# Retention, routed experts and a dense layer on one core: where tables, weights and last products are placed

**Trace summary.** How to read it: one execution, slowest core, us unless ns; L and a number is a source line. 1 busy time by engine, 2 the same in 40 slices (tenths; PEclk the granted TensorE clock), 3 DMA queues, 4 the chain that set the end, 5 groups by cost and what they waited for, 6 DMA issues and landing times.

```text
span 542.0 us, 9236 instructions
## 1 busy us (share of the span) xinstructions
PE 509.1 (94%) x3340; PEld 444.6 (82%) x3340; DVE 306.2 (56%) x586; ACT 239.9 (44%) x431; POOL 101.3 (19%) x95
## 2 busy tenths in 40 slices
PE   4978887999999999999899999999999999999993
PEld 3857666999999999999778888888888888888882
DVE  2785866686877767867563534454343535444320
ACT  1323522665675665666643434353333435343220
POOL 3314332140430412403381000021000003000002
PEclk9997987999999999999999999999999999999997
DMA  8999941947638557476385232234322235200002
GB/s 299 306 213 350 274 174 36 341 136 281 205 134 299 190 185 261 162 259 231 113 143 91 79 119 114 77 117 128 145 77 77 79 119 192 78 1 0 1 0 77
DMA packets 20796, 83.51 MB, mean 154 GB/s; under 512 B 6334, under 2 KB 6590, under 8 KB 13600
## 3 DMA queue, kind: packets, MB, share of 16 engines
q1 hardware_dynamic: 16560, 76.04, 43.0%
q0 software_dynamic: 3248, 6.69, 3.3%
q10 hardware_dynamic: 960, 0.39, 0.3%
HBM read 78.00 MB, written 6.35 MB: 156 GB/s over the span
## 4 chain that ended last, share of the span: by engine, by line
PE 88%; DVE 4%; DMA 3%; issue 3%; POOL 1%; POOLq 0%; ACT 0%; DVEq 0%
PE up_ps L960 14%; PE up_ps L962 14%; PE up_ps L961 14%; PE acc_ps L967 10%; PE acc_ps L961 8%; PE acc_ps L960 8%; PE acc_ps L962 8%; PE acc_ps L968 5%; DMA tile_in<-qkv 2%; PE sc_ps L824 2%; PE y_ps L861 1%; PE tp_ps L954 1%; DMA ct<-consts 1%; PE y_ps L838 1%; PE st_ps L853 1%
## 5 line engine op out<-in xcount | busy, mean ns | idle before, releaser
L671 DVE TENSOR_TENSOR w_lo<-stage,w_hi 128x1024 fp32r<-128x1024 f32 x112 | 142.9, 1282 | 0.1
L504 ACT CAST w_hi<-stage 128x1024 fp32r<-128x1024 f32 x112 | 115.8, 1041 | 0.0
L803 DVE TENSOR_TENSOR act_out<-up_ps,act_out 128x512 f32<-128x512 f32 x48 | 33.2, 692 | 143.5 <-ACT act_out L576 143.5
L576 ACT ACTIVATE act_out<-up_ps 128x512 f32<-128x512 f32 x48 | 28.7, 598 | 159.7 <-PE up_ps L962 159.7
L967 PE MATMUL acc_ps<-h_two,w_hi 128*128 128x432 f32 x256 | 82.5, 374 | 0.0
L960 PE MATMUL up_ps<-mid_hi,w_lo 128*128 128x512 f32 x192 | 75.8, 395 | 2.3 <-issue 1.9
L962 PE MATMUL up_ps<-mid_hi,w_hi 128*128 128x512 f32 x192 | 75.7, 394 | 0.0
L961 PE MATMUL up_ps<-mid_lo,w_hi 128*128 128x512 f32 x192 | 75.7, 394 | 0.0
L961 PE MATMUL acc_ps<-w_lo,h_two 128*128 128x512 f32 x192 | 75.3, 392 | 0.0
L960 PE MATMUL acc_ps<-w_hi,h_two 128*128 128x512 f32 x192 | 74.9, 390 | 0.0
L960 PE MATMUL up_ps<-x_two,w_lo 128*128 128x216 f32 x256 | 72.0, 281 | 2.9 <-DVE x_two L748 2.9
(11 more groups left out here) (126 smaller groups left out, 706.7 us busy)
## 6 DMA issues: line engine op xcount, KB each, us to landing
stage<-experts SPq DMA_DIRECT2D x32, 1024.0 KB, 5.7
stage<-dense SPq DMA_DIRECT2D x24, 1024.0 KB, 4.8
tile_in<-qkv SPq DMA_DIRECT2D x24, 512.0 KB, 10.0
token_rows<-x_wt SPq DMA_DIRECT2D x12, 256.0 KB, 11.5
out_sb<-decay SPq DMA_DIRECT2D x4, 256.0 KB, 7.9
act_out<-decay SPq DMA_DIRECT2D x2, 256.0 KB, 7.1
rows<-token_rows,pick POOLq DMA_INDIRECT x18, 5.8
ct<-consts ACTq DMA_DIRECT2D x1, 240.5 KB, 5.9
```

Of the source, the lines that this page charges most:

```text
L504: nc.scalar.copy(w_hi[:, ring, :, :], src).then_inc(hi_done, 1)
L576: nc.scalar.activation(act_out[:, g % 2, :], up_ps[:, g % 2, :], ACT.Sigmoid).then_inc(sig_done, 1)
L671: nc.vector.tensor_tensor(w_lo[:, ring, :, :], src, w_hi[:, ring, :, :].bitcast(F32), ALU.subtract).then_inc(lo_done, 1)
L803: nc.vector.tensor_tensor(act_out[:, g % 2, :], up_ps[:, g % 2, :], act_out[:, g % 2, :], ALU.mult).then_inc(silu_done, 1)
```

**Timings so far.**

| | before |
|---|---|
| median of 3 runs | 540.06 us |
| the profiled execution: its own time | 544.14 us |
| its span | 542.0 us |
| TensorE busy | 509.1 us (94%) |
| VectorE busy | 306.2 us (56%) |
| ScalarE busy | 239.9 us (44%) |
| GpSimd busy | 101.3 us (19%) |
| moved by DMA | 83.51 MB, mean 154 GB/s |
| first matmul starts | 7.20 us |
| last scores of a tile start (tile 11) | 67.56 us |
| first matmul of the experts starts | 89.10 us |
| first matmul of the dense layer starts | 266.05 us |
| last matmul starts | 532.50 us |

**Computes.**

```python
for t in range(S):     # B, H, S, D = 2, 8, 768, 64; gamma by head
    state = gamma * state + einsum('bhd,bhe->bhde', k[:, :, t], v[:, :, t])
    y[:, :, t] = scale * einsum('bhd,bhde->bhe', q[:, :, t], state)
x = y as (1536, 512)

logits = x @ w_gate                        # 8 experts, the best one is taken
expert_idx = argmax(logits, axis=1); gate_w = softmax at expert_idx
pos = place of the token among those of its expert; kept while pos < capacity (384)
out[i] = gate_w[i] * (relu(x[i] @ w1[e]) @ w2[e])      # w1 512 x 1024, w2 1024 x 512

h = out @ w_in; g = h * sigmoid(h); result = g @ w_out  # 512 x 2048, 2048 x 512
```

**Change tried.** The six decay tables (256 KB each) are no longer all loaded: the first is, and GpSimd makes the other five from it with one factor per chunk and head. The constants come in two transfers, the masks first, and tile 1 is requested when the first half of tile 0 is there. The weight units of pass 0 are requested behind the last tile, two before the first picks and two behind them, and ScalarE and VectorE split them later. The marks are made behind the ranks, and the placing of tile 9 is cut by banks. The arithmetic of the pass table moves from ahead of pass 0 to between its first four steps, so that pass 0 of VectorE stands by itself; the other engines start pass 0 when the number of passes is known. The two first up products of the dense layer stand in each width's branch and wait for an earlier pass. The last four down products run bank by bank, and the scatters take their numbers from `ids` itself.

```diff
+LAST = 4
+LATER = 3
...
-                if t < CHUNKS:
-                    sp.dma_start(decay_of(t), decay[t, :, :]).then_inc(decay_in[t], 16)
 
...
             for t in range(TILES):
+                if t == 1:
+                    sp.wait_ge(qk_in[0], 16)
                 load_tile(t)
                 if t >= 6:
                     store_rows(t - 6)
-                if t in (5, 7, 9):
-                    u = (5, 7, 9).index(t)
-                    load_unit(u, experts[0, u, :, :])
-            for u in range(3, UNITS):
+            for u in range(2):
                 load_unit(u, experts[0, u, :, :])
             for t in range(TILES - 6, LATE):
                 store_rows(t)
 
             sp.wait_ge(filed, 16 * LATE)
             load_picks(0)
+            for u in range(2, UNITS):
+                load_unit(u, experts[0, u, :, :])
             for t in range(LATE, TILES):
...
+            def decay_table(c0):
+                if c0 == 1:
+                    pool.wait_ge(decay_in, 16)
+                step = ct[:, C_STEP + c0 * DC:C_STEP + (c0 + 1) * DC]
+                nc.gpsimd.tensor_tensor(decay_of(c0).rearrange("p (c n) -> p c n", c=DC),
+                                        decay_of(0).rearrange("p (c n) -> p c n", c=DC),
+                                        step.unsqueeze(2).to_broadcast([PART, DC, PART]), ALU.mult
+                                        ).then_inc(decay_done, 1)
+
             def file_tokens(t):
...
+                if 1 <= t < CHUNKS:
+                    decay_table(t)
                 if t >= 3:
                     file_tokens(t - 3)
...
-            pool.wait_ge(table_done, 1)
+            pool.wait_ge(class_done, 1)
             n_pass = pool.value_load(passes[0:1, 0:1], min_val=EXPERTS, max_val=PASSES - 1)
-            pool.sem_inc(mid_done, 2)
+            pool.sem_inc(mid_done, 2 + 2 * LATER)
             with pool.Fori(0, n_pass) as p:
                 pool.wait_ge(picks_in, 16 * p + 32)
-                pool.wait_ge(rowsT_done, p + 1)
+                pool.wait_ge(half_done, 2 * p + 2)
                 pool.sem_inc(gather_turn, 1)
                 gather_rows(token_rows, last_row)
+                pool.wait_ge(table_done, 1)
                 col = pool.value_load(table[0:1, bass.ds(p, 1), 2], min_val=0, max_val=TOKENS)
                 for i in range(2):
                     ds = slice(2 * i, 2 * i + 2)
...
 
             def scatter_rows(b, j):
-                if j == 0:
-                    pool.wait_ge(out_free, 64 * b + 16)
-                    nc.gpsimd.tensor_copy(block_ids[:], ids[:, BLOCK // PART * b:BLOCK // PART * (b + 1)]
-                                          ).then_inc(block_ids_done, 1)
-                    pool.wait_ge(block_ids_done, b + 1)
-                pool.wait_ge(out_done, 4 * b + j + 5)
-                pool.indirect_dma_start(out, bass.IndirectOffsetOnAxis(ap=block_ids[:, j:j + 1], axis=0),
+                pool.wait_ge(out_done, 4 * b + j + 1)
+                at = BLOCK // PART * b + j
+                pool.indirect_dma_start(out, bass.IndirectOffsetOnAxis(ap=ids[:, at:at + 1], axis=0),
                                         out_sb[:, j, :], None).then_inc(out_free, 16)
 
...
         def _(act):
-            act.dma_start(ct[:], consts).then_inc(consts_in, 16)
+            act.dma_start(ct[:, 0:C_BEFORE], consts[:, 0:C_BEFORE]).then_inc(masks_in, 16)
+            act.dma_start(ct[:, C_BEFORE:], consts[:, C_BEFORE:]).then_inc(consts_in, 16)
+            act.dma_start(decay_of(0), decay).then_inc(decay_in, 16)
...
                 nc.scalar.copy(w_hi[:, ring, :, :], src).then_inc(hi_done, 1)
 
             for t in range(TILES):
-                if TILES - AHEAD <= t < TILES - 1:
-                    split_hi(t - TILES + AHEAD, 16)
                 if t >= 1:
                     copy_lT(t - 1)
                 if t >= 2:
@@ -517,19 +529,22 @@
             copy_lT(TILES - 1)
             weigh_rows(TILES - 2)
             softmax_sum(TILES - 1)
+            split_hi(0, 16)
+            split_hi(1, 16)
             weigh_rows(TILES - 1)
-            split_hi(AHEAD - 1, 16)
-
-            act.wait_ge(table_done, 1)
+
+            act.wait_ge(class_done, 1)
             n_pass = act.value_load(passes[0:1, 0:1], min_val=EXPERTS, max_val=PASSES - 1)
 
             def copy_xT(p1, i):
-                act.wait_ge(rowsT_done, p1 + 1)
+                act.wait_ge(half_done, 2 * p1 + i + 1)
                 nc.scalar.copy(x_two[:, 2 * i:2 * i + 2, 0, :],
                                tp_ps[:, i, :].rearrange("p (c n) -> p c n", c=2)).then_inc(xT_hi_done, 1)
 
             copy_xT(0, 0)
             copy_xT(0, 1)
+            split_hi(2, 16)
+            split_hi(3, 16)
...
@@ -552,6 +567,7 @@
                         copy_xT(p + 1, 0)
                         copy_xT(p + 1, 1)
                     if f == 3:
+                        act.wait_ge(table_done, 1)
                         col = act.value_load(table[0:1, bass.ds(p, 1), 2], min_val=0, max_val=TOKENS)
 
                 for c in range(DC):
...
 
             def scale_x(t):
                 dve.wait_ge(y_done, t + 1)
-                if t < CHUNKS:
-                    dve.wait_ge(decay_in[t], 16)
+                if t == 0:
+                    dve.wait_ge(decay_in, 16)
+                elif t < CHUNKS:
+                    dve.wait_ge(decay_done, t)
                 if t >= 3:
                     dve.wait_ge(x_ps_done, t - 2)
...
-                if t >= 2:
+                    prepare()
+                if 2 <= t < TILES - 1:
                     place_rows(t - 2)
-                if t >= TILES - LO_AHEAD:
-                    split_lo(t - TILES + LO_AHEAD, t - TILES + LO_AHEAD + 1)
                 if t >= 1:
                     choose_expert(t - 1)
+            place_rows(TILES - 3)
+            mark_rows(TILES - 3)
             scale_x(TILES - 1)
             read_ranks(TILES - 2)
             place_rows(TILES - 2)
+            mark_rows(TILES - 2)
             choose_expert(TILES - 1)
             read_ranks(TILES - 1)
             place_rows(TILES - 1)
+            mark_rows(TILES - 1)
...
+            def sum_up():
...
+            def find_passes():
...
+            def fill_table():
...
+                nc.vector.tensor_tensor(table[:, :, 2], vals[:, 1, :], r0[:], ALU.add).then_inc(table_done, 1)
+
+            def sort_places():
...
+            clear_tails(up_ps, 2)
+            split_lo(0, 1)
             split_xT(0, 0)
             split_xT(0, 1)
-
-            tshape = [PART, TILES, EXPERTS]
-            link(nc.vector.tensor_tensor(ohoff[:], onehot[:], offset.unsqueeze(1).to_broadcast(tshape), ALU.mult))
-            link(nc.vector.reduce_sum(offsum[:], ohoff[:], AX.X))
-            nc.vector.tensor_tensor(compact[:], offsum[:], pos[:], ALU.add).then_inc(compact_done, 1)
-
-            with dve.Fori(0, n_pass) as p:
+            split_lo(1, 2)
+            dve.wait_ge(x_wt_done, TILES)
+            clear_tails(acc_ps, 2).then_inc(acc_read, 4)
+            split_lo(2, 3)
+
+            def expert_pass(p, between):
                 for f in range(STEPS1):
                     dve.wait_ge(h_hi_done, STEPS1 * p + f + 1)
                     nc.vector.scalar_tensor_tensor(h_two[:, f % HBUF, 1, 0:WIDE], up_ps[:, f % 2, 0:WIDE], 0.0,
@@ -774,23 +815,30 @@
                         split_lo(f + LO_AHEAD, STEPS1 * p + f + LO_AHEAD + 1)
                     if f == STEPS1 - 2:
                         split_lo(f + LO_AHEAD + 1, STEPS1 * p + f + LO_AHEAD + 2)
+                    if f < len(between):
+                        between[f]()
                     if f == STEPS1 - 1:
...
-            dve.sem_inc(out_done, 4)
+            expert_pass(0, (sum_up, find_passes, fill_table, sort_places))
+            n_pass = dve.value_load(passes[0:1, 0:1], min_val=EXPERTS, max_val=PASSES - 1)
+            n_more = dve.value_load(passes[0:1, 1:2], min_val=EXPERTS - 1, max_val=PASSES - 2)
+            with dve.Fori(0, n_more) as p0:
+                expert_pass(p0 + 1, ())
+
...
-                if t == TILES - 1:
-                    last.then_inc(rowsT_done, 1)
+                    if t == TILES - 1 and c % 2 == 1:
+                        last.then_inc(half_done, 1)
...
-            pe.wait_ge(consts_in, 16)
-            pe.wait_ge(setup_done, 3)
             for t in range(TILES):
                 scores(t)
+                if t == 1:
+                    pe.wait_ge(consts_in, 16)
+                    pe.wait_ge(setup_done, 3)
...
-            place_late(LATE)
+            place_late(LATE, (0, 1))
             transpose_x(TILES - 1)
+            place_late(LATE, (2,))
             ranks(TILES - 1)
+            place_late(LATE, (3,))
             place_late(LATE + 1)
             place_gathered()
...
-                last.then_inc(rowsT_done, 1)
+                        if a == WIDE // PART - 1 and c == 1:
+                            last.then_inc(half_done, 1)
```

(191 more changed lines are left out.)

20 lines of the change are left out of this document (2 added, 18 removed).

**Outcome.** Run time went up by 2.6%.

The change makes the kernel slower: 553.70 us (552.25 to 554.29, 4 runs) against 539.52 us (536.97 to 540.96, 4 runs) for the kernel before in the same rounds. The ratio is 1.0255, with a 95% interval of 1.0220 to 1.0289; that is 14 us.

What follows compares the result with a forecast made beforehand. TensorE, busy 94% of the span, was taken to set the pace wherever fed; the change acts where it is not. 540 - 1.5 - 7 - 4 + 4.5 - 1 - 1.7 = 529.4 us; predicted 529.5, range 522 to 537.

Steps and rivals of the forecast that it cites:

- The term of pass 0: Pass 0: table built between its steps, done about 12 us in, next pass's rows wanted about 17 us in; 4.5 us charged.
- The step into pass 0: From the last tile to the first expert product: without the table, but still behind the gather, 4 us shorter.
- The front: Start and tile phase: first matmul 1.5 us earlier; 7 us back from tile loads, with 1.25 MB less loaded.
- The small terms: Dense layer and end of kernel: 1 us hidden by two early up products, 1.7 us gained at the end.
- The step into the dense layer: Before the dense layer: two early up products ahead of the branch's end hide 1 us.
- At the end: End of kernel: three of four scatters issued under the last products, 2.5 us less 0.8 us of waiting: 1.7 us gained.
- The slower way named: Passes 0 and 1 wait for late rows and weights, about 8 us each, front gives only 7: about 546 us; chance 0.07.

**Why the prediction was wrong.**

Forecast were 529.5 us (522 to 537; the terms, added to 540.06, give 529.4) and a gain; measured were 553.7 us against 539.5, 2.55% slower (interval 2.20% to 2.89%).

**The main cause is the late pass table.** Made between the first steps of pass 0, it was complete at 100.29 us, 12.7 us after the first expert product, where before it had been there 2.9 us ahead of it. SyncE can ask for the second pass's picks only from the table, and did so at 103.66 instead of 94.05. The gathered rows followed 12.4 us behind the picks' issue, as they had before (106.5 and 116.07), but now TensorE stood 9.54 us for them while ScalarE had stood 8.37 us for the second pass's weights. Pass 0 reached its transposes 28.5 us after its first product instead of 17.4, and the pass behind it took 24.5 us instead of 21.6: 14 us. With the table's arithmetic alone put back ahead of pass 0, the kernel took 0.9996 of the time of the kernel before (0.9953 to 1.0039; 542.2 us), which is those 14 us to within some 3.

**The term of pass 0 was mis-sized.** The prediction saw this wait and charged 4.5 us; it measured 14, 11.1 in pass 0 and 2.9 in the pass behind it. It had the table's time right (about 12 us in) and the time at which TensorE wants the rows (about 17). In between it set 6.4 us for picks and rows, read where they had come almost alone ("beside the weights more", without a figure). In fact SyncE needed 3.4 us from the table to the picks, and the rows came 10.9 us (first half) and 12.4 us (second half) behind these, with 4 MB of weights requested 0.7 us after them. The trace of before had this figure for the same step: picks at 94.05, rows in at 106.5. With it the prediction's own working gives 12.7 + 3.4 + 12.4 = 28.5 us, 11 more than the 17.4. The same trace also shows that the table had room: SyncE waited 4.6 us behind it for the last tile's numbers, so a table later by less than that would have kept nothing back there; it came 14.1 us later.

The stall was charged once, although the following pass lost 2.9 us as well. Some 2 of these are the clock, by an estimate from the traces: TensorE ran at a granted 0.50 from 114.6 to 120 us, after it had stood. Another 1.0 us is waiting between 122 and 130 us. VectorE's arithmetic itself is not the main cost: with the table ahead and the same arithmetic repeated in pass 0 the time was 542.6 us.

**The step into pass 0, "without the table" forecast 4 us shorter, was wrong in sign.** From the last tile's scores to the first expert product it took 28.2 us instead of 21.5. The prediction said that the gather would bound this step, and then priced it as before, although the change puts weights on both sides of it: two units ahead of the picks and two behind. The gather took 7.4 us instead of 3.5, and behind it the 16 transposes took 3.78 us instead of 2.05, at a granted clock of 0.50 (1.00 before). From the picks' issue to the first product it was 17.2 us (13.1 before); in the traces of three other runs with two units behind the picks it was 16.6 to 20.4 us, in three without them 11.2 to 12.6. With the table ahead in both, holding those two units back until the rows were in brought the gather to 3.5 us and the first product forward by 4.5 us. The Trainium skill has a rule that bears on this ("DMA: Bandwidth & Descriptors", section "Queues, rings and completion order"): every DMA engine takes its queues in turn, a packet at a time. The 7.4 against 3.5 us agree with it, for a gather on GpSimd's queue beside loads on SyncE's. The rest of the loss, 2.6 us from the last scores to the picks, is not explained: the filing of the numbers ahead of the picks took 9.9 us here and 6.2 before, but 5.9 to 8.5 in four other traces with the same two units ahead of it. The table alone was worth little in this step: with the weights back among the tiles, picks to first product took 11.2 us with the table in pass 0 and 12.6 with it ahead.

**The front came out near its forecast, partly by luck, and its gain did not reach the end.** 8.5 us were forecast for the start and the tile phase; the first matmul came 2.0 us earlier (5.17 against 7.20; 1.5 forecast) and the last scores 8.1 us earlier (59.43 against 67.56). The mechanism, tile loads held up by weight units and decay tables, was right in part only: with the weight units and five of the six decay tables gone the chain still stood 9.59 and 9.13 us for tile loads, where before its two long stretches were 10.27 us (for which the profile names no transfer) and 12.16. In the traces of five runs with the weights behind the tiles the last scores start at 59.4 to 61.5 us, in two with the weights back among them at 62.9 and 66.5. And behind the tiles stands a chain of transfers, not of arithmetic: numbers filed, picks read, rows gathered, and the second pass's picks behind the last filing. With the table alone put back the last scores came 6.1 us earlier than before, the first expert product 2.3, and the time was 0.9996 of before. With the two units held back as well, the first expert product came another 4.5 us earlier and the time stayed at 543.0 us, since the second pass's picks still went out at 90.8 us. Part of the front's gain may never have been there, since the trace of before is of an execution above its timed runs; how much is open.

**The small terms held.** The step into the dense layer, from the last transposes to the first down product, took 17.9 us instead of 18.4 (0.5 gained, 1 forecast): 1.88 us of issue ahead of the up products became 1.43 us within the third. At the end, from the last product to the end of the span, 6.8 us instead of 9.1, less 0.7 us of waiting for the last activation: 1.6 gained, 1.7 forecast.

**The range failed because the other side was mispriced too.** The slower way named, late rows and weights with tiles bound by their transfers, ended at 546 us with a chance of 0.07. The wait for the table was visible in the diff, and work that starts a chain of dependent transfers (from the table the picks, from the picks the rows) has to be priced by the whole chain under load.

**What to carry to other kernels.**

Before arithmetic is moved into the shadow of another stage, look for the transfers that start from its result: the price is the delay of the last transfer in that chain, not the engine time that was hidden. In the changed kernel the table cost nothing ahead of pass 0 (first product at 86.80 us with it there, at 87.61 without), because VectorE was waiting for gathered rows anyway. And bulk loads moved out of one stage land beside something else: small dependent transfers (indices, gathers) should be priced with those loads beside them, best by the same step elsewhere in the trace that already has them.

**What the hardware showed that was not expected.**

An indirect write of 128 numbers of 4 bytes took 3.4 to 10.5 us from its issue to its completion in the kernel before, 9.9 us on the chain of the kernel after, and up to 12.4 us in the run with both the table and the weights put back; a 1 KB load of picks took 2.0 to 3.4 us. The Trainium skill puts the fixed cost of a transfer issued by GpSimd at about 2 us ("DMA: Bandwidth & Descriptors", section "Anatomy of one DMA — SWDGE (gpsimd) path"). The indirect write, which GpSimd issues, took 3.4 us at the least in the kernel before and otherwise three times the 2 us or more; the picks, which SyncE issues, came near them.

The stall also cost clock: in the stretch from 104 to 118 us, in which TensorE worked 4.11 us, the granted clock averaged 0.72 (1.00 in the kernel before), and from 118 to 142 us it was still 0.95 (1.00 before). The first wide down products behind the wait start 0.57 us apart (117.53, 118.10, 118.68), ahead of it 0.31 us (93.35, 93.67, 93.98): the lower of the two levels, 1.2 GHz, after some 9 us in which TensorE stood. The kernel before has a low stretch of its own at the start of pass 0 (0.58 from 87 to 95 us), so how much of the 14 us is clock is open.

Executions of one kernel scatter widely here: 25 of the kernel before ran from 537.90 to 545.32 us.
